# Rows per tile of the expert layer: 240 made 256

**Profiler page.** One profiled execution on the slowest core, in us unless ns is written; L12 is line 12 of the kernel. 1 busy time (PEld: TensorE's weight loads), 2 busy tenths in 40 slices (PEclk: granted clock), 3 DMA queues, 4 the chain that ended last, 5 costly groups with the idle time before them and its releaser, 6 DMA issues.

```text
span 440.4 us, 9525 instructions
## 1 busy us (share of the span) xinstructions
PE 400.6 (91%) x3224; PEld 357.2 (81%) x3225; DVE 250.3 (57%) x483; ACT 230.3 (52%) x502; POOL 79.0 (18%) x100
## 2 busy tenths in 40 slices
PE   6999995397999999999999996599899899989987
PEld 5888783296999999999989895499787789978875
DVE  1576778775474746464646454335877441586740
ACT  4866665154464646464646462135666452466643
POOL 1011112011010101010000000730288300025330
PEclk9999998589999999999999999599999999999999
DMA  8958795777877776767767921542200030220003
GB/s 267 347 187 278 248 392 185 243 254 244 287 260 248 262 258 237 279 240 264 250 202 267 328 102 45 150 137 74 71 1 2 2 115 29 71 71 0 0 0 143
DMA packets 32354, 77.55 MB, mean 176 GB/s; under 512 B 3834, under 2 KB 4090, under 8 KB 32330
## 3 DMA queue, kind: packets, MB, share of 16 engines
q1 hardware_dynamic: 25642, 58.28, 39.2%
q0 software_dynamic: 4224, 14.68, 9.7%
q10 hardware_dynamic: 2464, 4.27, 2.7%
HBM read 56.18 MB, written 17.89 MB: 168 GB/s over the span
## 4 chain that ended last, share of the span: by engine, by line
PE 74%; issue 10%; DMA 7%; POOL 2%; DVE 2%; ACT 2%; SPq 1%; POOLq 1%; ACTq 0%; DVEq 0%
PE bank L1239 7%; PE bank L1240 7%; PE bank L1241 7%; PE bank L1226 6%; PE bank L1224 6%; PE bank L1225 6%; PE bank L1343 5%; PE bank L1328 5%; PE bank L1310 3%; PE bank L1314 3%; PE bank L1285 3%; PE bank L1284 3%; PE bank L1286 3%; POOL tokens_by_expert L448 2%; DMA tokens_by_expert<-zero 2%
## 5 line engine op out<-in xcount | busy, mean ns | idle before, releaser
L1224 PE MATMUL bank<-xh,w1h 128*128 128x240 f32 x256 | 71.1, 278 | 0.9 <-DVE xl L904 0.9
L1225 PE MATMUL bank<-xl,w1h 128*128 128x240 f32 x256 | 70.9, 277 | 0.0
L1226 PE MATMUL bank<-xh,w1l 128*128 128x240 f32 x256 | 70.8, 277 | 0.0
L898 DVE TENSOR_TENSOR w2l<-raw,w2h 128x1024 fp32r<-128x1024 f32 x32 | 37.2, 1221 | 42.7 <-ACT w2h L582 42.6
L582 ACT ACTIVATE w2h<-raw 128x1024 fp32r<-128x1024 f32 x32 | 31.7, 1051 | 47.8 <-PE bank L1241 45.7
L1239 PE MATMUL bank<-w2h,hh 128*128 128x512 f32 x128 | 50.6, 395 | 0.0
L1224 PEld LDWEIGHTS bank<-xh,w1h 128*128 128x128 f32 x256 | 49.4, 193 | 1.3 <-DVE xl L904 1.0
L499 POOL TENSOR_SCALAR att<-att,stat,mixw 128x128 f32<-128x128 f32 (+5 forms) x48 | 34.1, 719 | 88.9 <-DVE stat L1054 88.9
L1240 PE MATMUL bank<-w2l,hh 128*128 128x512 f32 x128 | 49.9, 390 | 0.0
L1241 PE MATMUL bank<-w2h,hl 128*128 128x512 f32 x128 | 49.8, 389 | 0.0
L1225 PEld LDWEIGHTS bank<-xl,w1h 128*128 128x128 f32 x256 | 49.4, 193 | 0.3
(11 more groups left out here) (161 smaller groups left out, 863.3 us busy)
## 6 DMA issues: line engine op xcount, KB each, us to landing
raw<-in_w SPq DMA_DIRECT2D x64, 512.0 KB, 6.2
tokens_by_expert<-zero POOLq DMA_DIRECT2D x8, 512.0 KB, 6.5
xr<-tokens_by_expert POOLq DMA_DIRECT2D x8, 512.0 KB, 4.2
kt_in<-in_kT SPq DMA_DIRECT2D x12, 256.0 KB, 4.9
q_in<-in_qT SPq DMA_DIRECT2D x12, 256.0 KB, 3.5
out<-osb SPq DMA_DIRECT2D x12, 256.0 KB, 2.0
outputs_by_expert<-zero SPq DMA_DIRECT2D x6, 480.0 KB
v_in<-in_vR SPq DMA_DIRECT2D x11, 256.0 KB, 4.2
```

What stands on the lines that cost most here:

```text
L898: dve.tensor_tensor(part(low), raw[:, q, :], part(high).bitcast(F32), ALU.subtract).then_inc(w_lo, 1)
L1224: pe.matmul(to, w1h[:, dc, at], xh[:, dc, 0:TILE], start=(dc == 0), stop=False)
L1225: pe.matmul(to, w1h[:, dc, at], xl[:, dc, 0:TILE], start=False, stop=False)
L1226: last = pe.matmul(to, w1l[:, dc, at], xh[:, dc, 0:TILE], start=False, stop=(dc == DC - 1))
```

**Starting point.**

| what | before |
|---|---|
| time, median of 3 executions | 442.62 us (441.96 to 444.69) |
| the profiled execution: its own time, its span | 441.96 us, 440.4 us |
| TensorE matmul busy (PE) | 400.6 us, 91% |
| TensorE weight load busy (PEld) | 357.2 us, 81% |
| VectorE busy (DVE) | 250.3 us, 57% |
| ScalarE busy (ACT) | 230.3 us, 52% |
| GpSimd busy (POOL) | 79.0 us, 18% |
| HBM traffic over the span | 168 GB/s |
| granted TensorE clock, 240 to 260 us / 260 to 280 us | 1.00 / 0.88 |

**Reference program.**

```python
def reference(q, k, v, moe, moe2):            # B = 2, S = 768, D = 512
    x = decayed_linear_attention(q, k, v)     # 8 heads of 64, as B x S x D
    # expert layer: 8 experts, w1 is 8 x 512 x 1024, w2 is 8 x 1024 x 512
    logits = x @ w_gate
    local_gate = sigmoid(x @ w_local)
    for b in range(B):
        prev_e = -1
        for s in range(S):
            fresh_e = argmax(logits[b, s])
            e = fresh_e if (s == 0 or local_gate[b, s] < 0.5) else prev_e
            prev_e = e
            p = softmax(logits[b, s])
            h = np.maximum(x[b, s] @ w1[e], 0.0)
            out[b, s] = p[e] * (h @ w2[e])
    # second layer: 4 attention experts, the best 2 of each token mixed
    return attention_experts(out, moe2)
```

**Change tried.** The tile is 256 rows, and the separate width `TW` is gone. So the matmuls with `w1` are 256 columns wide, the relu and the split of its result take whole banks of 512 elements a row and not 2 pieces of 240, and each tile stores 256 rows in two parts of 128. The two fills of the 16 spare columns of `hh` and `hl`, and what waits for them, are gone. `MAXT`, the most tiles of one expert, goes from 7 to 6, and `MAX_TILES`, the most in all, from 14 to 13. The rows of `ys` of tiles beyond the eighth, cleared beforehand, are 5 x 256 and not 6 x 240. The order of the instructions is otherwise the same.

```diff
-TILE = 240
-TW = 256
-TH = TW // P
-MAXT = -(-(B * S) // TILE)
+TILE = 256
+TH = TILE // P
+MAXT = (B * S) // TILE
 MAX_TILES = (B * S + (E - 1) * (TILE - 1)) // TILE + 1
-REGION = B * S + TW
+REGION = B * S + TILE
...
         @block.sync
-                sp.dma_start(rows(ys, g * TILE, TILE).rearrange("(p a) n -> p (a n)", p=TILE // 2), zero[0:TILE // 2, :]).then_inc(ey_stored, 16)
+                sp.dma_start(rows(ys, g * TILE, TILE).rearrange("(p a) n -> p (a n)", p=P), zero[:, :]).then_inc(ey_stored, 16)
...
         # ScalarE
-            act.wait_ge(zeroed, 1)
             act.wait_ge(lead_in, 16)
             decay_values(0)
-            for spare in (hh, hl):
-                act.activation(spare[:, :, TILE:TW], zero[:, 0:FB * (TW - TILE)].rearrange("p (a n) -> p a n", a=FB),
-                               ACT.Copy).then_inc(spare_set, 1)
...
                 for th in range(TH):
-                    live = min(P, TILE - th * P)
                     act.wait_ge(ey_done, TH * (n - 1) + th + 2)
                     act.activation(ysb[:, th, :], bank[:, 6 + th, :], ACT.Copy).then_inc(ey_ready, 1)
...
-                    act.dma_start(rows(ys, row, live), ysb[0:live, th, :]).then_inc(ey_stored, 16)
+                    act.dma_start(rows(ys, row, P), ysb[:, th, :]).then_inc(ey_stored, 16)
...
-                        act.activation(hh[:, 2 * q:2 * q + 2, 0:TILE], bank[:, q, :].rearrange("p (a n) -> p a n", n=TW)[:, :, 0:TILE],
+                        act.activation(hh[:, 2 * q:2 * q + 2, :].rearrange("p a n -> p (a n)"), bank[:, q, :],
                                        ACT.Relu).then_inc(hh_ready, 1)
...
         # VectorE
-                        dve.scalar_tensor_tensor(part(hl), bank[:, q, :].rearrange("p (a n) -> p a n", n=TW)[:, :, 0:TILE], 0.0, part(hh).bitcast(F32),
+                        dve.scalar_tensor_tensor(part(hl), bank[:, q, :], 0.0, part(hh).bitcast(F32),
                                                  ALU.max, ALU.subtract).then_inc(hl_ready, 1)
...
         # TensorE
-            pe.wait_ge(spare_set, 2)
...
-                        to = bank[:, fb // 2, (fb % 2) * TW:(fb % 2) * TW + TILE]
+                        to = bank[:, fb // 2, (fb % 2) * TILE:(fb % 2 + 1) * TILE]
                         for dc in range(DC):
-                            pe.matmul(to, w1h[:, dc, at], xh[:, dc, 0:TILE], start=(dc == 0), stop=False)
-                            pe.matmul(to, w1h[:, dc, at], xl[:, dc, 0:TILE], start=False, stop=False)
-                            last = pe.matmul(to, w1l[:, dc, at], xh[:, dc, 0:TILE], start=False, stop=(dc == DC - 1))
+                            pe.matmul(to, w1h[:, dc, at], xh[:, dc, :], start=(dc == 0), stop=False)
+                            pe.matmul(to, w1h[:, dc, at], xl[:, dc, :], start=False, stop=False)
+                            last = pe.matmul(to, w1l[:, dc, at], xh[:, dc, :], start=False, stop=(dc == DC - 1))
```

More of the change, by code:

```diff
@@ L97, in shape_constants @@
     small[:, C_ROWB:C_ROWB + E] = base.reshape(-1)
-    small[:, C_PADMIN] = TW
+    small[:, C_PADMIN] = TILE
     return decay.astype(np.float32), small.astype(np.float32)
@@ L196, in build_kernel @@
         xr = sb("xr", [P, TH, D])
-        xh, xl = sb("xh", [P, DC, TW], F32R), sb("xl", [P, DC, TW], F32R)
-        hh, hl = sb("hh", [P, FB, TW], F32R), sb("hl", [P, FB, TW], F32R)
+        xh, xl = sb("xh", [P, DC, TILE], F32R), sb("xl", [P, DC, TILE], F32R)
+        hh, hl = sb("hh", [P, FB, TILE], F32R), sb("hl", [P, FB, TILE], F32R)
         ysb = sb("ysb", [P, TH, D])
@@ L240, in build_kernel @@
             sem("tile_in"), sem("tileT_done"), sem("xh_ready"), sem("xl_ready"))
-        spare_set = sem("spare_set")
         h_done, hh_ready, hl_ready = sem("h_done"), sem("hh_ready"), sem("hl_ready")
@@ L400, in _ @@
             for g in range(E, MAX_TILES):
-                sp.dma_start(rows(ys, g * TILE, TILE).rearrange("(p a) n -> p (a n)", p=TILE // 2), zero[0:TILE // 2, :]).then_inc(ey_stored, 16)
+                sp.dma_start(rows(ys, g * TILE, TILE).rearrange("(p a) n -> p (a n)", p=P), zero[:, :]).then_inc(ey_stored, 16)
             for s in range(XRING):
                 sp.wait_ge(scattered[s], 16 * NB // XRING)
-            sp.dma_start(xr[:, :, :], rows(xs, 0, TW).rearrange("(a p) n -> p a n", p=P)).then_inc(first_tile_in, 16)
+            sp.dma_start(xr[:, :, :], rows(xs, 0, TILE).rearrange("(a p) n -> p a n", p=P)).then_inc(first_tile_in, 16)
             sp.wait_ge(pads_ready, 1)
-            r = sp.value_load(pad_i[0:1, 0:1], min_val=0, max_val=E * REGION - TW)
-            sp.dma_start(rows(xs, r, TW).rearrange("(p a) n -> p (a n)", p=P), zero[:, :]).then_inc(first_padded, 16)
+            r = sp.value_load(pad_i[0:1, 0:1], min_val=0, max_val=E * REGION - TILE)
+            sp.dma_start(rows(xs, r, TILE).rearrange("(p a) n -> p (a n)", p=P), zero[:, :]).then_inc(first_padded, 16)
             with sp.Fori(0, E - 1) as e:
@@ L441, in _ @@
             pool.wait_ge(zeroed, 1)
-            pool.dma_start(rows(xs, 0, TW).rearrange("(p a) n -> p (a n)", p=P), zero[:, :]).then_inc(first_cleared, 16)
+            pool.dma_start(rows(xs, 0, TILE).rearrange("(p a) n -> p (a n)", p=P), zero[:, :]).then_inc(first_cleared, 16)
             pool.wait_ge(first_cleared, 16)
@@ L451, in pad @@
             def pad(e):
-                r = pool.value_load(pad_i[0:1, bass.ds(e, 1)], min_val=0, max_val=E * REGION - TW)
-                pool.dma_start(rows(xs, r, TW).rearrange("(p a) n -> p (a n)", p=P), zero[:, :]).then_inc(padded, 16)
+                r = pool.value_load(pad_i[0:1, bass.ds(e, 1)], min_val=0, max_val=E * REGION - TILE)
+                pool.dma_start(rows(xs, r, TILE).rearrange("(p a) n -> p (a n)", p=P), zero[:, :]).then_inc(padded, 16)
             def load_tile(r):
-                pool.dma_start(xr[:, :, :], rows(xs, r, TW).rearrange("(a p) n -> p a n", p=P)).then_inc(tile_in, 16)
+                pool.dma_start(xr[:, :, :], rows(xs, r, TILE).rearrange("(a p) n -> p a n", p=P)).then_inc(tile_in, 16)
             pool.wait_ge(pads_ready, 1)
@@ L470, in expert_loads @@
                     g = pool.snap(tb + j)
-                    r = pool.value_load(r_col(R_NEXT + MAXT * e + j), min_val=0, max_val=E * REGION - TW)
+                    r = pool.value_load(r_col(R_NEXT + MAXT * e + j), min_val=0, max_val=E * REGION - TILE)
                     if padding:
@@ L600, in tile_out @@
                     act.wait_ge(ey_ready, TH * (n - 1) + th + 2)
-                    row = nc.s_assert_within((n - 1) * TILE + th * P, 0, MAX_TILES * TILE - live,
+                    row = nc.s_assert_within((n - 1) * TILE + th * P, 0, MAX_TILES * TILE - P,
                                              skip_runtime_bounds_check_because=
                                              "there are at most MAX_TILES tiles, and n is at least one")
-                    act.dma_start(rows(ys, row, live), ysb[0:live, th, :]).then_inc(ey_stored, 16)
+                    act.dma_start(rows(ys, row, P), ysb[:, th, :]).then_inc(ey_stored, 16)
             act.wait_ge(route_ready, 1)
@@ L944, in expert @@
                     for q in range(4):
-                        part = lambda m: m[:, 2 * q:2 * q + 2, 0:TILE]
+                        part = lambda m: m[:, 2 * q:2 * q + 2, :].rearrange("p a n -> p (a n)")
                         dve.wait_ge(hh_ready, 4 * g + q + 1)
-                        dve.scalar_tensor_tensor(part(hl), bank[:, q, :].rearrange("p (a n) -> p a n", n=TW)[:, :, 0:TILE], 0.0, part(hh).bitcast(F32),
+                        dve.scalar_tensor_tensor(part(hl), bank[:, q, :], 0.0, part(hh).bitcast(F32),
                                                  ALU.max, ALU.subtract).then_inc(hl_ready, 1)
@@ L1202, in turn_tile @@
                             dc = 2 * j + c
-                            last = pe.transpose(bank[:, 4 + j, c * TW + th * P:c * TW + (th + 1) * P],
+                            last = pe.transpose(bank[:, 4 + j, c * TILE + th * P:c * TILE + (th + 1) * P],
                                                 xr[:, th, dc * P:(dc + 1) * P], ident)
```

**After the run.** New time over old: 1.0103, so slower.

| | before | after |
|---|---|---|
| time, median of 8 executions each | 442.79 us (441.96 to 445.12) | 447.65 us (446.78 to 449.4) |
| ratio after / before | | 1.0103, 95% interval 1.0081 to 1.0125 |
| profiled execution: own time, span | 441.96 us, 440.4 us | 449.13 us, 447.6 us |
| PE busy | 400.6 us | 408.5 us |
| one tile (transposes to transposes) | 22.5 us | 23.3 us |

The kernel is slower by 1.0%.

What follows compares the result with a forecast made beforehand. The prediction took TensorE to bound the expert layer: 442.6 us plus 4.6 us for wider tiles and 0.25 us for the last store, less about 0.4 us for removed work, makes 447.0 us, expected between 445.2 and 448.8 us.

Steps and rivals of the forecast that it cites:

- Main cause: Expert layer, matmuls with w1: 256 columns make each tile 0.65 us longer, eight tiles 5.2 us.
- Eight tiles before and after: Expert layer: no expert has more than 240 tokens, so tiles of 256 rows save none of the 8 tiles.
- The size of a step: Matmuls with w1: 0.424 ns for a column beyond 240, so 6.8 ns more a step for 16 columns.
- the 4.6 us of the forecast: Expert layer: eight tiles grow by 5.2 us, the first 0.65 us is hidden, and 4.6 us is left.
- The first tile's part is hidden: First tile: its 0.65 us of growth vanishes in TensorE's 2.6 us wait for the second tile's rows.
- Removed work off the path: Spare-column fills ran in a ScalarE gap; shorter clearing and smaller routing tables save some tenths, about 0.4 us in the sum.
- The last store, +0.25 us: End of the expert layer: 16 more rows in the last store add at most 0.25 us, estimated by bytes.

**Why the prediction was right, and where it was off.**

The forecast was 447.0 us, 1% over before, on the ground that no expert has more than 240 tokens, so that a larger tile saves none and widens all. Measured: 447.65 us against 442.79 us. The main cause is the width of the matmuls with w1: each step from one to the next went from 111.7 to 120.0 ns. The steps one by one:

**Main cause: right.** The 768 matmuls with w1, 256 columns wide and not 240, are the slowdown. With only their width changed the kernel took 448.6 us against 443.77 us (ratio 1.0121, 1.0064 to 1.0177); with all of the change but that width it took 442.05 us (0.996, 0.9925 to 0.9995). TensorE was busy for all of the 146 us from 114 to 260 us, before and after, at a granted clock of 1.00, so each longer step went straight into the time.

**Eight tiles before and after: right.** The group of the first of the three matmuls ran 256 times in both, 32 times a tile.

**The size of a step: too small.** The prediction drew a straight line between the steps at 240 and at 512 columns and took 0.424 ns a column, 6.8 ns for 16. Measured is 8.3 ns: 111.7 to 120.0 ns. Seven tiles of 96 steps are 5.6 us by that (7 x 96 x 8.3 ns), and the two traces show +5.65 us from the first transposes inside the tiles to the last, seven tiles on, not the 4.6 us of the forecast. What was wrong is the straight line. The steps measured, all at a granted clock of 1.00 (260 and 384 are 71 steps each of other matmuls of the kernel before, from 362.81 and 371.45 us):

| moving columns | weight columns | step of start to start |
|---|---|---|
| 208 | 64 | 96.0 ns |
| 208 | 128 | 111.8 ns |
| 240 | 128 | 111.7 ns |
| 248 | 128 | 114.9 ns |
| 256 | 128 | 120.0 ns |
| 260 | 128 | 120.0 ns |
| 384 | 128 | 174.6 ns |
| 512 | 128 | 227.1 ns |

Below 240 columns the line fails because something else sets the step: with 208 columns it is 111.8 ns, the same as with 240, and with weight blocks of 64 columns, not 128, it is 96.0 ns. So up to about 240 columns the load of the next weight block holds the step, and above that the columns do. This does not explain the 8.3 ns, however: a step held up by the load at 240 columns would make the next 16 columns cheaper than the line, and they were dearer. The steps above 240 don't rise evenly. The prediction's line gives 115.1 ns at 248, 118.5 at 256, 120.2 at 260 and 172.8 at 384; 248 and 260 columns lie on it within 0.2 ns, 256 and 384 lie 1.5 and 1.8 ns above it. The 8 columns from 248 to 256 cost 5.1 ns and the 4 from 256 to 260 nothing. What makes 256 dear wasn't tried; that cause stays open.

The Trainium skill, page "TensorE: Matmul & The Clock Gate", section "LDWEIGHTS (loading the stationary operand)", gives the load as the block's columns / 1.2 in ns, 107 ns for 128 and 53 ns for 64. The runs agree within 5 ns where the load holds the step: 112 ns at 208 and 240 columns with 128 weight columns; with 64 the step is 96 ns, and no run shows the load of 64 alone. Its section "Back-to-back issue gap" says that both the load and the matmul set the spacing, with which the runs agree too, but gives about 131 ns as the sustained spacing at 512 columns; here it is 227.1 ns for fp32r operands, and the measurement decides.

**The first tile's part is hidden: right.** In its first tile TensorE waits for the rows of the second, so a longer first tile only shortens that wait. With the width alone changed, the second tile's transposes started at 102.48 us against 102.36 us before, and the wait fell from 2.6 to 1.4 us.

**Removed work off the path: right, with one thing open.** The prediction held that the fills of the 16 spare columns cost nothing and that the shorter clearing and the smaller tables save some tenths. ScalarE's next instruction behind the fills waited 2.16 us for its constants before and 2.06 us after. For a larger saving speaks that the kernel with all but the width was 0.4% faster than before, 1.8 us. Against it speaks that on the same chip the whole change and the width alone took the same, 448.64 and 448.6 us, and that the width alone cost 4.8 us by the medians, also less than the 5.5 us that its tiles grew. What goes with the difference is the granted clock: on that chip seven of nineteen executions of the kernel before had a mean of 0.968 or more, with a median of 442.40 us, and twelve less, with one of 444.32 us; with all of the change but the width all ten had 0.968 or more, with a median of 442.05 us. Over all runs the mean was 0.968 or more in 35 of 47 executions of kernels with the rest of the change, whatever their width, and in 10 of 31 without it. Whether the lower clock costs the time or only comes with what does, and what keeps it up, is not shown.

**The last store, +0.25 us: wrong in sign.** The prediction added 0.25 us because the last store has 16 rows more. Its 128 rows landed in 1.98 us in both profiles of the changed kernel, the 112 rows of the kernel before in 2.26 us. That the forecast came within 0.7 us of the time is in part luck: the tiles cost 1.1 us more than forecast, and the medians lie 4.9 us apart, 0.8 us less than the tiles alone make.

**What to carry to other kernels.**

Before a tile is made wider, count how many tiles the data has: where every group already fits into one, a larger tile only adds columns that no token uses. Where matmuls and weight loads alternate one to one, as here, look for the width at which the load stops holding the step: a narrower moving operand buys nothing (208 columns as slow as 240), and a wider one is paid for at once. And a price for a column that is drawn between two widths says nothing below that meeting, and above it can be some nanoseconds off at one width (8.3 ns and not 6.8 for these 16 columns); over 672 steps that was 1 us. Where it matters, measure the very width.

**What the runs showed that was not expected.**

A wait of TensorE can cost more than its length. In the kernel before, it waited 2.6 us for the second tile's rows, the granted clock stayed at 1.00 and the 8 transposes behind it took 1.10 us. In three executions whose rows came later it waited 4.5 to 5.2 us, and the same transposes took 1.97 us. The stretches of the run with 208 columns (us, PE busy and count, granted clock, DMA share, GB/s):

```profile
102.00:105.00 3.00, 0.41 (x2) 0.85 0.92 362
105.00:108.00 3.00, 3.00 (x13) 0.58 0.06 25
108.00:111.00 3.00, 3.00 (x14) 1.00 0.64 197
```

In the run with 248 columns the stretch from 105 to 108 us had a granted clock of 0.50, the lower of TensorE's two levels (1.2 GHz against 2.4). From those transposes to the next tile's it took 24.11 us with 208 columns, against 22.50 us for its later tiles, and 24.62 against 22.84 us with 248; before, 22.71 against 22.51 us. In the third, with 208 columns and half of each weight block, it was 23.55 against 20.99 us. So 1.9 to 2.6 us of longer wait went with 1.4 to 2.4 us of slower work behind it (24.11 - 22.50 less 22.71 - 22.51 is 1.4 us). A single execution of a kernel with this wait can therefore differ by several microseconds for reasons that need have nothing to do with its edit.

The last store of the expert layer is shorter with more rows: 128 rows landed in 1.98 us in all three profiles of kernels that store 128, and 112 rows in 2.26 to 2.28 us in all five of kernels that store 112. What makes the smaller store the slower one wasn't tried.
